# Single copies of q and k and a new order in the head and the last step, with drains on GpSimd in the expert stage

**Trace summary.** How to read it: one execution, slowest core, us unless ns; L and a number is a source line. 1 busy time by engine, 2 the same in 40 slices (tenths; PEclk the granted TensorE clock), 3 DMA queues, 4 the chain that set the end, 5 groups by cost and what they waited for, 6 DMA issues and landing times.

```text
span 1122.2 us, 18063 instructions
## 1 busy us (share of the span) xinstructions
PE 1080.2 (96%) x5820; PEld 936.0 (83%) x5821; DVE 687.0 (61%) x1607; ACT 545.3 (49%) x1303; POOL 277.6 (25%) x448
## 2 busy tenths in 40 slices
PE   6799999999999999999999999999999999999995
PEld 5689899889889889989989989887787787777883
DVE  4688867776777776787777754654745224752221
ACT  4576664555564565465555433533634224542221
POOL 3433232423232332232232320104212001301000
PEclk9899999999999999999999999999999999999998
DMA  8335212221222121221131114316655112811110
GB/s 261 115 126 177 69 48 65 81 64 44 75 70 65 53 93 44 74 72 65 50 96 45 47 50 166 113 50 243 249 194 186 47 37 57 315 32 47 37 35 22
DMA packets 44489, 106.03 MB, mean 94 GB/s; under 512 B 10302, under 2 KB 17342, under 8 KB 44416
## 3 DMA queue, kind: packets, MB, share of 16 engines
q1 hardware_dynamic: 29760, 54.47, 15.8%
q0 software_dynamic: 11632, 39.62, 9.6%
q10 hardware_dynamic: 3024, 11.01, 3.0%
HBM read 89.85 MB, written 16.29 MB: 95 GB/s over the span
## 4 chain that ended last, share of the span: by engine, by line
PE 76%; DVE 11%; ACT 5%; issue 5%; DMA 1%; POOL 1%; POOLq 0%; DVEq 0%; ACTq 0%
PE triple L784 19%; PE triple L798 19%; PE triple L997 13%; PE triple L974 11%; PE double L708 3%; PE triple L755 2%; PE double L813 2%; DVE r L1406 1%; PE triple L743 1%; PE double L984 1%; PE triple L984 1%; PE triple L952 1%; DVE h2lo L1408 1%; DMA y<-yrow,out_idx 1%; DVE rmax L1352 1%
## 5 line engine op out<-in xcount | busy, mean ns | idle before, releaser
L784 PE MATMUL triple<-xthi,wset 128*128 128x384 f32 x1024 | 290.1, 343 | 0.7 <-DVE xtlo L1401 0.5
L798 PE MATMUL triple<-wset,h2hi 128*128 128x512 f32 x768 | 247.7, 403 | 1.5 <-DVE h2lo L1408 1.5
L784 PEld LDWEIGHTS triple<-xthi,wset 128*128 128x128 f32 x1024 | 188.9, 189 | 5.9 <-DVE xtlo L1401 3.2
L997 PE MATMUL triple<-wset,eht 128*128 128x512 f32 x672 | 176.0, 404 | 1.4 <-DVE eht L1532 1.4
L784 PE MATMUL triple<-xtlo,wset 128*128 128x384 f32 x512 | 173.6, 339 | 0.0
L974 PE MATMUL triple<-wset,ext 128*128 128x512 f32 x672 | 167.5, 398 | 0.0
L798 PEld LDWEIGHTS triple<-wset,h2hi 128*128 128x128 f32 x768 | 136.7, 189 | 24.7 <-DVE h2lo L1408 2.0
L798 PE MATMUL triple<-wset,h2lo 128*128 128x512 f32 x384 | 151.7, 395 | 0.0
L1125 ACT ACTIVATE r<-triple 128x384 f32<-128x384 f32 x128 | 62.4, 487 | 179.7 <-PE triple L784 179.5
L974 PEld LDWEIGHTS triple<-wset,ext 128*128 128x128 f32 x672 | 124.4, 189 | 26.2
L997 PEld LDWEIGHTS triple<-wset,eht 128*128 128x128 f32 x672 | 122.5, 190 | 28.1 <-issue 3.8
(11 more groups left out here) (192 smaller groups left out, 1648.1 us busy)
## 6 DMA issues: line engine op xcount, KB each, us to landing
raw_qk<-qk SPq DMA_DIRECT2D x64, 454.0 KB, 3.3
stage<-w_exp POOLq DMA_DIRECT2D x48, 512.0 KB, 5.5
xg<-expert_rows SPq DMA_DIRECT2D x29, 257.0 KB, 2.7
raw_v<-v SPq DMA_DIRECT2D x55, 128.0 KB, 2.2
mlp_stage<-w_mlp ACTq DMA_DIRECT2D x13, 512.0 KB, 4.0
stage<-w_exp SPq DMA_DIRECT2D x8, 512.0 KB, 6.5
stage<-w_exp ACTq DMA_DIRECT2D x8, 512.0 KB, 3.8
raw_vs<-vs SPq DMA_DIRECT2D x8, 256.0 KB, 3.0
```

What stands on the lines that cost most here:

```text
L784: mm = pe.matmul(up[j % 2][:, 0:BT], w_in[:, a, j // 2, c, P * (j % 2):P * (j % 2) + P], xt[par][b][:, c, :], start=c == 0 and (a, b) == P ...
L798: mm = pe.matmul(acc[q][:, :], h2[a][:, j % 2, P * q:P * q + P], w_out[:, b, j, :], start=j == 0 and (a, b) == PASSES[0], stop=j == NJ - 1 ...
L997: mm = pe.matmul(yps[:, :], eht[a][:, P * c:P * c + P], w2[par][:, b, c, :], start=c == 0 and (a, b) == PASSES[0], stop=c == FC - 1 and (a ...
```

**Old kernel.**

| quantity | before |
| --- | --- |
| median of 3 runs | 1122.29 us (1122.22 to 1123.11) |
| profiled execution, its own time and its span | 1123.64 us, 1122.2 us |
| TensorE busy, matmuls and weight loads | 1080.2 us (96%), 936.0 us (83%) |
| VectorE, ScalarE, GpSimd busy | 687.0 us (61%), 545.3 us (49%), 277.6 us (25%) |
| TensorE busy from 20 to 30, 30 to 40, 40 to 53 us | 7.03, 8.68 and 8.80 us |
| granted clock of TensorE from 40 to 53 us | 0.82 |

**Task.**

```python
def _attn_ref(q, k, v, n_sink, window):
    scores = scale * np.matmul(q, k.transpose(0, 1, 3, 2))
    keep = is_sink | in_window
    scores = np.where(keep, scores, -1000000000.0)
    a = softmax(scores)                    # exp, sum, division
    return np.matmul(a, v)
def _moe_ref(x, w_in, w_out):
    h = np.maximum(x @ w_in, 0.0)
    return h * h @ w_out
def _moe2_ref(x, w_gate, w_output_gate, w1, w2):
    e_idx = np.argmax(x @ w_gate, axis=1)
    gate_w = probs[np.arange(N), e_idx]
    eom = 1.0 / (1.0 + np.exp(-(x @ w_output_gate)))
    for e in range(E):
        mask = e_idx == e
        ye = np.maximum(x[mask] @ w1[e], 0.0) @ w2[e]
        out[mask] = gate_w[mask, None] * eom[mask, e, None] * ye
```

**Modification.** In the head, q and k of a head are loaded once, to 64 partitions, two heads to a buffer, and the scores contract over 64 rows with the whole scale. A dummy exponential at the start loads ScalarE's table. VectorE's subtraction for a weight piece comes one head later. The masks and exponentials of head 8 (the first of block 1) and the split of q and k of head 9 come before the output of the head stage is put together. In the last block's last step the first expert tile and the second hidden tile go ahead of the weight pieces; the rows of the other blocks are finished one step earlier. GpSimd drains before the stores of each expert.

```diff
 def load_head_qk(n):
-    if n >= 3:
-        sp.wait_ge(scored, 3 * (n - 2))
-    sp.dma_start(raw3[n % 3][:, :], qk_in[n:n + 1]...)
+    if n >= 6:
+        sp.wait_ge(scored, 3 * (n - 3))
+    sp.dma_start(raw_head[n], qk_in[n:n + 1, 0:D, :]...)
 load_head_qk(0)
 load_head_qk(1)
+load_head_qk(2)
 load_head_v(0)
...
# GpSimd
+pool.drain()
 stores(0)
 with pool.Fori(1, E - 2) as e:
     load_weights(e + 2)
+    pool.drain()
     stores(e)
+pool.drain()
 stores(E - 2)
+pool.drain()
 first, n = stores(E - 1)
...
# ScalarE, head
+act.wait_ge(filled, 1)
+nc.scalar.activation(expz[:, :], esum[:, :], ACT.Exp).then_inc(exp_loaded, 1)
+act.wait_ge(exp_loaded, 1)
 exps_all(0)
...
-if u - 1 in HEAD_PIECES:
-    load_piece(HEAD_PIECES[u - 1] + STAGED)
+if u - 2 in HEAD_PIECES:
+    load_piece(HEAD_PIECES[u - 2] + STAGED)
+if u == H - 2:
+    split_qk(H + 1)
 sinks(0, tb)
-split_qk(H + 1)
+exps_all(H)
 for c in range(KC - 1):
     x_out(0, c, 0)
...
-exps_all(H)
# ScalarE, block_of
 hidden(t, js[0])
+if t == NB - 1 and i == 7:
+    slot_hi(0)
+    hidden(t, js[1])
...
# VectorE, head
 for u in range(H - 1):
-    if u + 2 < H:
-        merge_all(u + 2)
+    if u + 2 == H:
+        dve.wait_ge(masks_ready, 2)
+    merge_all(u + 2)
     normalise(u + 1, (u + 1) % 2)
-    if u in HEAD_PIECES:
-        mlp_weights_lo(HEAD_PIECES[u])
+    if u - 1 in HEAD_PIECES:
+        mlp_weights_lo(HEAD_PIECES[u - 1])
+split_qk(H + 1)
 sinks(0, tb)
...
-dve.wait_ge(masks_ready, 2)
-merge_all(H)
-split_qk(H + 1)
 normalise(H, 0)
# VectorE, block_of
 if t == NB - 1 and i == 7:
     slot_lo(0)
     keep_gates(0)
+    hidden(t, js[1])
...
-if route and i == (4 if t == NB - 1 else 6):
+if t == NB - 1 and i == 4:
     finish_rows(t - 1)
...
 if route and i == (3 if t == NB - 1 else 5):
     place(t - 1, counts=t == NB - 1)
+    if t < NB - 1:
+        finish_rows(t - 1)
```

More of the change, by code:

```diff
@@ L57 @@
 VPADS = 4
-PAIR = 0.5 * SCALE
 ROW = DM + 2
@@ L215, in build @@
         assert end <= pt_at + 2 * QB * 2 * P * 4
-        raw3 = [raw_qk, raw_qk1, raw_qk2]
+        pairs = [raw_qk, raw_qk1, raw_qk2, raw_qk1, raw_qk2]
+        raw_head = [pairs[n // 2][D * (n % 2):D * (n % 2) + D, :] for n in range(H + 1)]
         vpad, end = put("vpad", [P, VPADS, VB, 2, D], F32, at=wset_end - VPADS * 2 * VB * D * 4)
@@ L273, in build @@
         qk_raw = sem("qk_raw")
-        qk_raw1 = sem("qk_raw1")
-        qk_raw2 = sem("qk_raw2")
-        raw3_in = [qk_raw, qk_raw1, qk_raw2]
+        head_in = [sem(f"head_in{n}") for n in range(H + 1)]
+        exp_loaded = sem("exp_loaded")
         vpad_in = [sem(f"vpad_in{i}") for i in range(VPADS)]
@@ L392, in load_head_qk @@
             def load_head_qk(n):
-                if n >= 3:
-                    sp.wait_ge(scored, 3 * (n - 2))
-                sp.dma_start(raw3[n % 3][:, :], qk_in[n:n + 1].rearrange("a p c -> p (a c)")).then_inc(raw3_in[n % 3], 16)
+                if n >= 6:
+                    sp.wait_ge(scored, 3 * (n - 3))
+                sp.dma_start(raw_head[n], qk_in[n:n + 1, 0:D, :].rearrange("a p c -> p (a c)")).then_inc(head_in[n], 16)
             def load_head_v(n):
@@ L403, in load_qk @@
             def load_qk(n):
-                sp.wait_ge(qk_lo, n - H - 1)
+                if isinstance(n, int) and n == H + 1:
+                    sp.wait_ge(scored, 6)
+                else:
+                    sp.wait_ge(qk_lo, n - H - 1)
                 sp.dma_start(raw_qk[:, :], qk_in[bass.ds(n, 1)].rearrange("a p c -> p (a c)")).then_inc(qk_raw, 16)
@@ L422, in _ @@
             load_head_qk(1)
+            load_head_qk(2)
             load_head_v(0)
-            load_head_qk(2)
+            load_head_qk(3)
             load_head_v(1)
             load_mlp(0)
-            load_head_qk(3)
             load_vs(0)
+            load_head_qk(4)
             load_head_v(2)
-            load_head_qk(4)
+            load_head_qk(5)
+            load_mlp(1)
             load_head_v(3)
-            load_mlp(1)
-            load_head_qk(5)
+            load_qk(H + 1)
             load_head_qk(6)
@@ L440, in _ @@
             load_head_v(6)
-            load_head_qk(9)
             load_head_v(7)
@@ L713, in scores_all @@
                 first = m < H
-                src = raw3[m % 3]
-                pe.wait_ge(raw3_in[m % 3], 16 * (m // 3) + 16)
+                src = raw_head[m]
+                pe.wait_ge(head_in[m], 16)
                 if m >= 2:
@@ L834, in head @@
             def head():
-                pe.wait_ge(filled, 4 if n_sink else 2)
+                pe.wait_ge(filled, 5 if n_sink else 3)
                 for m in range(3):
@@ L1049, in split_qk @@
             def split_qk(m):
-                act.wait_ge(qk_raw, 16 * (m - H + 3))
+                act.wait_ge(qk_raw, 16 * (m - H))
                 act.wait_ge(scored, 3 * m)
@@ L1065, in exps_all @@
                 act.wait_ge(masked, 3 * m + 3)
-                nc.scalar.activation(nmax[:, m % 2, :], rmax[:, m % 2, :], ACT.Copy, scale=-PAIR).then_inc(nmax_ready, 2)
+                nc.scalar.activation(nmax[:, m % 2, :], rmax[:, m % 2, :], ACT.Copy, scale=-SCALE).then_inc(nmax_ready, 2)
                 if m >= 2:
@@ L1072, in exps_all @@
                     nc.scalar.activation(sc[m % 2][:, q, :], triple[m % 2][:, q, P:P + SC], ACT.Exp,
-                                         bias=nmax[:, m % 2, q:q + 1], scale=PAIR,
+                                         bias=nmax[:, m % 2, q:q + 1], scale=SCALE,
                                          accum_out=rsum[:, m % 2, q:q + 1]).then_inc(exped, 1)
@@ L1214, in block_of @@
                         gate_exps(t - 1)
-                    if t == NB - 1 and i == 7:
-                        slot_hi(0)
                     for k in BLOCK_PIECES.get(i, ()) if lead == 0 else ():
@@ L1220, in block_of @@
                         split_qk(n + 2)
-                    if len(js) > 1:
+                    if len(js) > 1 and not (t == NB - 1 and i == 7):
                         hidden(t, js[1])
@@ L1480, in head @@
             def head():
+                dve.memset(esum[:, :], 0.0).then_inc(filled, 1)
                 for i in range(2):
```

**Effect.** Faster: a run takes 0.99% less time than it did.

The changed kernel takes 1111.07 us (median of 5, 1109.91 to 1113.08) against 1122.42 us: ratio 0.9901, 95% interval 0.989 to 0.9912, so 11.35 us faster.

A forecast was written before the change was run, and what follows sets the result against it. TensorE, busy for 96% of the span, was taken to set the time. Terms of 0.7 + 1.28 + 2.5 + 2.0 + 1.2 = 7.7 us, cut to 7.0 for overlap, gave 1115.3 us, between 1111.0 and 1119.5.

The forecast's parts named there:

- Routing, taken as 0: Blocks before the last: finishing routed rows one step earlier touches a stretch where TensorE doesn't wait, so 0 us gained.
- Drains, taken as hidden and 0: Expert stage: GpSimd already waits for VectorE before a store, so a drain that only empties the engine costs 0 us.
- strongest way to the other side: Six drains behind weight loads each delay store and TensorE about 2 us: about 1127 us; chance of slower 0.05.
- Head, 6.5 us of terms: About first 53 us: shorter first load 0.7, table load gone 1.28, later subtraction 2.5, head 8's work earlier 2.0.
- the 5.8 us forecast for it: Head without single copies: table load gone 1.28 us, later subtraction 2.5, head 8's masks and exponentials earlier 2.0.
- Last step, 1.2 us: Last block's last step: hidden tile ahead of weight pieces ends a TensorE wait of 1.5 us, taken as 1.2.

**Why the time was right and half of the sum was not.**

The time, 1111.07 us, lay just inside the range (1111.0 to 1119.5), 4.2 us under the forecast of 1115.3. That it lay inside is luck: about 7 us came from a move priced at nothing, and two effects of the drains of over 8 us each, neither of them in the sum, cancelled. The terms came out as follows.

- **Routing, taken as 0: wrong, and the largest steady gain.** The prediction said that the earlier finishing of routed rows touches a stretch where TensorE doesn't wait. It did wait there: between 75 and 740 us the trace before has five waits of its products for exponentials, of at most 0.9 us and 4.4 in all, and six of its weight loads, 7.0 us in all. The rows that the prediction names cover the first 55 us and 715 to 800 us, and none of the blocks between. The short routing operations sat on VectorE one step before the end of each block (from 214.71 to 216.04 us in one block), ahead of the masks of the next head, and VectorE was full there (no pause above 0.2 us from 210.7 to 222.0 us). Moved alone into the kernel before they brought 7.2 us (1123.14 to 1115.92); put back alone they cost 6.9 (1111.07 to 1118.00).
- **Drains, taken as hidden and 0: the net was nearly right, the reason wrong.** The prediction's strongest way to the other side, a drain that holds GpSimd until the weight loads land, is what happened: the drains after loads lasted 5.6 to 14.1 us, stores came late, and TensorE lost 8.2 us of its lead in the expert stage. What the prediction missed is that the program ends with a drain of its own, 8.8 us in which nothing runs, and that the added drains cut it to 0.3 us, so that the end gave 8.7 us back. Cost and gain cancel: without the drains the kernel took 1110.34 us, within the spread of the changed one. With only the last one kept, at a place where GpSimd waits anyway, it took 1101.52 us.
- **Head, 6.5 us of terms: 5.1 measured.** The waits named are gone: VectorE's 5.8 us for the weight cast is 0.2, TensorE's waits of 3.1 us for normalised scores and 2.3 us for exponentials have no row, the table load of 1.28 us has left the chain. The term that failed is the single copies: half the bytes were to take 0.7 us off the first load, and took 0.16 (3.63 to 3.47 us). As a whole they cost: with the double copies and their order of loads back, the kernel with one drain took 1097.87 us instead of 1101.52, and its lead after the head was 9.0 us over the kernel before, so the rest of the new head gave more than the 5.8 us forecast for it. The clock is part of this: TensorE reached 2.4 GHz at 9.7 us instead of 23.0. Whether the rows, the bytes or the order of the loads did this was not separated. The Trainium skill (TensorE: Matmul & The Clock Gate, What's actually happening) says that the engine starts throttled and activity releases it; the trace agrees as to the start, with six score products of the changed kernel taking 2.46 us at 16.83 us and 1.29 us at 22.33.
- **Last step, 1.2 us: right.** The lead over the kernel before grew by 1.3 us there, and TensorE's wait for the hidden tile fell from 1.5 to 0.2 us. This is read from the two traces; no run undid it alone.

The main cause of the measured gain is thus the earlier routing, about 7 of the 11.35 us between the medians (13.8 between the two profiled executions), shown in both directions; the new head, about 5 us net of what the single copies cost, is read from the trace, where its parts were not undone one by one; the drains add up to almost nothing.

**What to carry to other kernels.**

Look at the end of the trace: if nothing runs there while GpSimd drains, one drain placed earlier, where GpSimd waits anyway and few loads are in flight, takes those microseconds away (here 8.8), while a drain behind large loads held back the stores after it (TensorE lost 8.2 us). Sum short waits that recur in each block before calling a stretch free of waits: about 1 us in each of six blocks was worth 7 us, and it hung on eleven tiny operations placed ahead of a mask. Measure the parts of a bundled change alone, since this one held single copies that cost 3.65 us and drains that cost as much as they gave.

**What the runs showed of the hardware that was not expected.**

- In these traces a GpSimd drain lasts until the transfers in flight from its own queue have landed, and then for longer the more transfers that queue has issued since the drain before, landed or not: 0.73 to 0.76 us after the last packet for 9 transfers, 2.16 for 41, 7.28 for 104, and 8.81 for 107 with none in flight. Whether it goes by transfers or by their packets was not tried.
- With score products of 64 rows TensorE reached 2.4 GHz at 22.2 to 23.6 us in four kernels (the changed one, and those without the drains, with the last alone and with the routing put back), with no gap of TensorE from 12 to 33 us but one of 0.3 us in one of them. With 128 rows it did so at 9.7 us in the same new order of the head's work, at 17.5 us in the kernel before, and at 7.8 us in that kernel with the routing moved (with a fall at 11.2 and a rise at 14.6 us), though TensorE stood more often in all three. The loads differ too between the two groups, so the rows are not shown to be the cause.
- Half the bytes over half the partitions landed no sooner: the nine loads of q and k of 227 KB landed after 4.3 us in the median, and so did the ten of 454 KB in the first 30 us of the kernel before. From 1 to 12 us the DMA engines were busy for 0.96 of the time and moved 226 GB/s, against 0.94 and 300 GB/s before; the order of the loads differs too.
